# Reordering one turn of a chunked recurrence on TensorE: both groups step by step, one pair's grams later

### What does this kernel compute?

```python
def _attn_ref(r, k, v, w, a, b):
    B, H, S, D = r.shape                     # 4, 8, 768, 40
    state = np.zeros((B, H, D, D), dtype=np.float32)
    y = np.zeros_like(r)
    for t in range(S):
        y[:, :, t] = np.einsum('bhd,bhde->bhe', rt, state)
        Sa = np.einsum('bhde,bhe->bhd', state, at)
        state_decay = state * wt[:, :, None, :] - np.einsum('bhd,bhe->bhde', Sa, bt)
        state = state_decay + np.einsum('bhd,bhe->bhde', vt, kt)
    return y.astype(np.float32)

x = _moe_ref(attention output as 3072 x 320, w_gate, w_val, w_out)    # sigmoid(x Wg) * (x Wv), then Wo
return _moe2_ref(x, w1, w2, w3, w_out)                                # max(x W1, x W2, x W3), then Wo
```

### What was edited?

The list of one turn is rewritten: both groups go through each chain step back to back, with transposes and grams put between one step and the next. The grams of the prefetched pair (`ga`) move to the end of the turn and are then those of the pair four ahead. `inv` and `lab` stand together after `sa`. The part of the outputs that reads the state becomes a step of its own (`sr`), the increment waits for the sum alone (`sum_done`) instead of the scaled state, and one load of v is issued earlier in its turn.

```diff
@@ -39,24 +39,30 @@
 
 
 TURN = (
-    ("inv", 0), ("sa", 0), ("ga", 0), ("am", 1),
-    ("sa", 1), ("vt", 0), ("scan", 0),
-    ("t1", 0), ("ga", 1), ("vt", 1), ("scan", 1),
-    ("t1", 1), ("labc", 0),
-    ("low", 0), ("gr", 0), ("labc", 1), ("lab", 0),
-    ("low", 1), ("vt", 2), ("scale_a", 0),
-    ("t2", 0), ("y", 0), ("vt", 3), ("sid", 0),
-    ("t2", 1), ("scale_kb", 0),
-    ("inc", 0), ("gr", 1), ("sid", 1), ("kb", 0),
-    ("inc", 1), ("am", 0), ("kb", 1), ("scale_kb", 1),
-    ("y", 1), ("v", 0), ("kb", 2), ("kb", 3), ("v", 1),
+    ("sa", 0), ("sa", 1), ("sid", 1), ("labc", 0), ("labc", 1), ("inv", 0), ("lab", 0),
+    ("vt", 0), ("vt", 1), ("kb", 0),
+    ("t1", 0), ("t1", 1), ("scan", 0),
+    ("gr", 0),
+    ("low", 0), ("low", 1), ("scan", 1),
+    ("vt", 2), ("vt", 3),
+    ("t2", 0), ("t2", 1), ("scale_a", 0),
+    ("kb", 1), ("kb", 2), ("am", 0),
+    ("sid", 0), ("sr", 0), ("scale_kb", 0), ("scale_kb", 1),
+    ("y", 0), ("inc", 0),
+    ("ga", 0), ("am", 1),
+    ("inc", 1),
+    ("kb", 3), ("gr", 1),
+    ("sr", 1), ("v", 0), ("v", 1),
+    ("y", 1),
+    ("ga", 1),
 )
 LEAD_IN = (
-    ("ga", 0), ("am", 1), ("ga", 1), ("labc", 0), ("labc", 1), ("lab", 0), ("scan", 0), ("kb", 0), ("kb", 1), ("scan", 1),
-    ("scale_a", 0), ("am", 0), ("kb", 2), ("kb", 3), ("scale_kb", 0), ("scale_kb", 1), ("v", 0), ("v", 1),
+    ("labc", 0), ("labc", 1), ("lab", 0), ("kb", 0), ("kb", 1), ("scan", 0), ("scan", 1),
+    ("scale_a", 0), ("am", 0), ("kb", 2), ("kb", 3), ("scale_kb", 0), ("scale_kb", 1),
+    ("ga", 0), ("am", 1), ("ga", 1), ("v", 0), ("v", 1),
 )
-PAIR_OF = {"sa": 0, "t1": 0, "low": 0, "t2": 0, "inc": 0, "sid": 0, "vt": -1, "gr": -1, "y": -1, "v": 1,
-           "ga": 3, "kb": 3, "labc": 3, "scan": 4, "scale_a": 4, "scale_kb": 4}
+PAIR_OF = {"sa": 0, "t1": 0, "low": 0, "t2": 0, "inc": 0, "sid": 0, "vt": -1, "gr": -1, "sr": -1, "y": -1, "v": 1,
+           "kb": 3, "labc": 3, "ga": 4, "am": 4, "scan": 4, "scale_a": 4, "scale_kb": 4}
 
 
 def steps(turn):
@@ -70,13 +76,11 @@
             if turn % 2:
                 continue
             k = turn
-        elif name == "am":
-            k = turn + (3 if x == 1 else 4)
         else:
             k = turn + PAIR_OF[name]
         if not 0 <= k < PAIRS:
             continue
-        if name == "sid" and k == 0 or name == "inc" and k == PAIRS - 1:
+        if name in ("sid", "sr") and k == 0 or name == "inc" and k == PAIRS - 1:
             continue
         yield name, k, x
 
@@ -176,6 +180,7 @@
         ds_done = sem("ds_done")
         sum_done = sem("sum_done")
         s_done = sem("s_done")
+        sr_done = sem("sr_done")
         y_done = sem("y_done")
         y_kept = sem("y_kept")
 
@@ -239,13 +244,14 @@
             def turn(k):
                 if k + 5 < PAIRS:
                     load_a(k + 5)
+                if 1 <= k and k + 2 < PAIRS:
+                    load_v(k + 2)
+                if k + 5 < PAIRS:
                     load_w(k + 5)
                 if 1 <= k:
                     store(k - 1, 0)
                 if 1 <= k < PAIRS:
                     load_r(k, 0)
-                if 1 <= k and k + 2 < PAIRS:
-                    load_v(k + 2)
                 if k + 5 < PAIRS:
                     load_kb(k + 5)
                 if 1 <= k:
@@ -401,7 +407,7 @@
 
             def increment(k, g):
                 n = 2 * k + g
-                pe.wait_ge(s_done, n)
+                pe.wait_ge(sum_done, n)
                 pe.wait_ge(u2_kept, n + 1)
                 for s in group(g):
                     for h in (1, 0):
@@ -452,15 +458,21 @@
                               r_m[:, s, :, :], start=s % 4 == 0, stop=True, skip_group_check=True)
                 last.then_inc(pg_done, 1)
 
+            def state_outputs(k, g):
+                pe.wait_ge(y_kept, 2 * k + g)
+                pe.wait_ge(ld_r[g], 16 * k + 16)
+                pe.wait_ge(tr_kept, TR_USE["sid", k, g] + 1)
+                for s in group(g):
+                    for h in (1, 0):
+                        at = s % GS * PT
+                        last = mm(p_y[both(h), at:at + PT], s_rows[both(h), k % 2, s, :], r_m[both(h), s, h, :],
+                                  start=s % GS == 0, stop=True, skip_group_check=True)
+                last.then_inc(sr_done, 1)
+
             def outputs(k, g):
                 pe.wait_ge(y_kept, 2 * k + g)
                 if k > 0:
-                    pe.wait_ge(tr_kept, TR_USE["sid", k, g] + 1)
-                    for s in group(g):
-                        for h in (1, 0):
-                            at = s % GS * PT
-                            mm(p_y[both(h), at:at + PT], s_rows[both(h), k % 2, s, :], r_m[both(h), s, h, :],
-                               start=s % GS == 0, stop=True, skip_group_check=True)
+                    pe.wait_ge(sr_done, 2 * (k - 1) + g + 1)
                 pe.wait_ge(pg_kept, kept_g("gr", k, g))
                 for s in group(g):
                     for h in (1, 0):
@@ -496,6 +508,8 @@
                         gram_a(k, x)
                     elif name == "gr":
                         gram_r(k, x)
+                    elif name == "sr":
+                        state_outputs(k, x)
                     elif name == "y":
                         outputs(k, x)
 
```

### What does the profiler show before the change?

One profiled execution on the slowest core, in us unless ns is written; L12 is line 12 of the kernel. 1 busy time (PEld: TensorE's weight loads), 2 busy tenths in 40 slices (PEclk: granted clock), 3 DMA queues, 4 the chain that ended last, 5 costly groups with the idle time before them and its releaser, 6 DMA issues. The chain is left out here.

```text
span 1122.5 us, 25047 instructions
## 1 busy us (share of the span) xinstructions
PE 1025.4 (91%) x10832; PEld 887.4 (79%) x10832; DVE 489.1 (44%) x652; ACT 349.1 (31%) x636; POOL 231.1 (21%) x375
## 2 busy tenths in 40 slices
PE   3454999999999997899999999999997999999997
PEld 2354888898899896788888888888885888888886
DVE  6664587675473223552324223332225542333432
ACT  1232455554355432433222222222223211111111
POOL 0194849485764600000000000000000000000000
PEclk9565599998599979899999999999998999999999
DMA  4370154554242215730000200000002100000000
GB/s 138 92 214 18 48 152 136 137 139 120 69 113 82 84 45 125 187 96 1 29 1 20 63 1 1 0 0 0 0 0 65 44 24 24 1 24 12 12 23 23
DMA packets 46382, 66.31 MB, mean 59 GB/s; under 512 B 19308, under 2 KB 36204, under 8 KB 45036
## 3 DMA queue, kind: packets, MB, share of 16 engines
q1 hardware_dynamic: 46284, 64.87, 20.8%
HBM read 56.99 MB, written 7.86 MB: 58 GB/s over the span
## 5 line engine op out<-in xcount | busy, mean ns | idle before, releaser
L322 POOL TENSOR_TENSOR inv_step<-inv 128x30 f32<-128x30 f32 (+9 forms) x180 | 117.8, 655 | 140.0 <-DVE inv L579 126.4
L1032 DVE TENSOR_TENSOR hid<-gate,gbank 128x512 f32<-128x512 f32 x72 | 49.5, 687 | 203.6 <-ACT gate L978 203.6
L763 PE MATMUL mbank<-x_hi,w_hi 128*128 128x512 f32 x324 | 127.5, 393 | 6.7 <-DVE w_lo L1217 6.7
L763 PE MATMUL mbank<-x_hi,w_lo 128*128 128x512 f32 x324 | 126.9, 392 | 0.0
L330 POOL TENSOR_TENSOR inv<-inv,inv_step 128x30 f32<-128x30 f32 (+9 forms) x180 | 111.4, 619 | 14.1
L978 ACT ACTIVATE gate<-gbank 128x512 f32<-128x512 f32 x72 | 43.1, 598 | 225.9 <-PE gbank L763 225.9
L442 PE MATMUL bank<-a_m,lent_w 104*128 104x128 f32 x384 | 66.2, 343 | 38.6 <-ACT a_m L630 19.1
L442 PEld LDWEIGHTS bank<-a_m,lent_w 104*128 104x128 f32 x384 | 60.9, 249 | 41.2 <-issue 35.1
L763 PE MATMUL gbank<-x_hi,g_hi 128*128 128x512 f32 x216 | 84.9, 393 | 9.0 <-DVE v_lo L1012 9.0
L1234 DVE TENSOR_TENSOR hid<-hid,mbank 128x512 f32<-128x512 f32 x72 | 49.4, 687 | 96.9 <-PE mbank L763 93.5
L763 PE MATMUL mbank<-x_lo,w_hi 128*128 128x512 f32 x216 | 85.2, 394 | 0.0
(11 more groups left out here) (117 smaller groups left out, 1931.4 us busy)
## 6 DMA issues: line engine op xcount, KB each, us to landing
lent_w<-kb_in SPq DMA_DIRECT2D x12, 832.0 KB
vu_rows<-v_in SPq DMA_DIRECT2D x12, 832.0 KB, 6.9
r_m<-r_in SPq DMA_DIRECT2D x24, 416.0 KB
lent_x<-w_in SPq DMA_DIRECT2D x12, 429.8 KB
a_t<-a_in SPq DMA_DIRECT2D x12, 416.0 KB
x<-y_t SPq DMA_DIRECT2D x96, 40.0 KB
out<-o_sb SPq DMA_DIRECT2D x6, 640.0 KB, 3.2
lent_w<-moe_w SPq DMA_DIRECT2D x18, 128.0 KB, 2.3
```

Of the source, the lines that this page charges most:

```text
L322: product = nc.gpsimd.tensor_tensor(part, column, row, op=ALU.mult)
L763: last = mm(out, w, x, start=n == 0, stop=n == len(seq) - 1)
L1032: nc.vector.tensor_tensor(hid[:, m % 2, :], gate[:, m % 2, :], p_val[m % 2][:, :], op=ALU.mult).then_inc(hid_done, 1)
```

### How long did it take before?

| | |
|---|---|
| time, median of 3 runs | 1122.37 us (1117.6 to 1124.62) |
| the profiled execution: its own time, its span | 1124.26 us, 1122.5 us |
| PE busy, whole span | 1025.4 us (91%) |
| DVE, ACT, POOL busy | 489.1, 349.1, 231.1 us |
| mean granted TensorE clock | 0.925 |
| PE busy and clock, 150 to 200 us | 48.98 of 50 us, 1.00 |
| PE busy and clock, 250 to 300 us | 47.30 of 50 us, 0.72 |
| PE busy and clock, 500 to 1122 us (dense layers) | 609.15 of 622 us, 0.99 |

### Did it help?

Change in run time: +4.4%.

The changed kernel takes 1171.22 us (median of four; 1161.43 to 1192.66) against 1119.98 us for the kernel before, measured once more than in the table before: ratio 1.0436, 95% interval 1.0335 to 1.0537. Medians here are of all executions, while ratios leave out those in a slower state, such as the one of 1192.66 us, so the two do not divide out exactly. The profiled execution took 1171.23 us, with a span of 1169.5 us.

What follows compares the result with a forecast made beforehand. TensorE was taken to set the pace of the recurrence. Nine turns of 4.5 us (40 us) plus 5 us, less 5 us of old waits, on 1122 gave 1162 us; a few us for the clock made 1168, range 1118 to 1225.

Steps and rivals of the forecast that it cites:

- The wait at kb 0: Start of a turn: TensorE waits about 2.5 us for the PSUM bank that `vt` 0 filled, in each turn with `labc`.
- The second wait: Behind `t2`: `sr` 0 waits about 2 us for the copy of `sid` 0, which ScalarE reaches after `u2`, `kb`, `am`.
- The clock: In the recurrence: new gaps may cause more falls to the lower level, which halves the work's speed; a few us added.
- at the lower clock ScalarE keeps up and the waits vanish: In the recurrence: when the clock is low, ScalarE keeps pace with TensorE and the new waits disappear; no size given.
- The prediction's way to the other side: Recurrence: smaller gaps, timely inverses, no lower clock near 270 and 390 us; some 25 us back, about 1097 us; faster 0.14.

### Why the prediction came out right in its number and only partly in its reasons

**The main cause.** In the new order ScalarE's copies of `lab_rows` (2.54 us) stand ahead of the copy that frees the PSUM bank of the transposes, so TensorE stands idle for 2.5 us a turn in front of `kb` 0, the turn's first transpose of k and b (19.8 us in eight turns), and at seven of these eight waits the granted clock falls to 0.50. In the chain, from the first solve to the last output, idle time rose by 23.4 us and busy time, for 20 instructions fewer, by 24.4 us: together the 47.8 us by which it grew. Moving those copies behind the first solve's, and VectorE's plain scans ahead of its transpose of `lab_rows`, with TensorE's new order untouched, gave 1123.95 us, a ratio of 1.0 (0.9949 to 1.0051) to the kernel before, where the change had stood at 1.0436.

**The wait at kb 0 was right in place and size.** The prediction counted TensorE's way to `kb` 0 as 4 us, ScalarE's way to the freed bank as 6.5 us, and the wait as about 2.5 us in nine turns. The trace has 2.5 us in seven of eight turns (the first of the nine has no transposes ahead of `kb` 0), TensorE's way at 3.9 us and the bank free after 6.4 us. This came from adding up what each of the two engines has to do, in its own order, from the start of the turn: the copies' durations in the profile before were enough.

**The second wait was a misreading.** The prediction put some 2 us a turn in front of `sr` 0 (the part of the outputs that reads the state), which was said to need the copy of `sid` 0 (the transposed state) of the same turn. It does not: `sr` works on the pair before, whose state was copied one turn earlier. The changed kernel's timeline shows it:
```profile
208.04 0.81 PE L423 MATMUL bank<-ident,s_t 40*40 40x40 f32 x32 [0.89 <-ACT kb_rows L644]
...
208.68 1.07 PE L468 MATMUL bank<-r_m,s_rows 40*40 40x64 f32 x32
209.64 0.44 ACT L644 ACTIVATE s_rows<-bank 104x320 f32<-104x320 f32 x1
```
L468 is `sr`; it starts 0.96 us before the copy that it was said to wait for. What is there is 0.89 us ahead of `sid` 0 (L423), for the bank that `kb` 1 filled, 2.7 us in three turns. Nine turns of 2 us, 18 us, were counted.

**The clock was sized too small.** "A few us" (1162 to 1168) were put down for it; busy time in the chain grew by 24.4 us. The prediction also held that at the lower clock ScalarE keeps up and the waits vanish. In the trace the clock was back at 1.00 before the next `kb` 0 in seven of the eight turns, and the full 2.5 us wait stood there. The one wait that met the lower clock (at 0.50 from 158.5 to 168.8 us) was still 1.97 us long:
```profile
162.17 0.96 PE L431 MATMUL bank<-ident,lent_w 104*128 104x104 f32 x4 [1.97 <-ACT vu_t L644]
```
Two runs price the clock. With the wait filled by added matmuls of 4.63 us a turn, the kernel took 1144 us instead of 1171 and the clock in the chain was 0.96 instead of 0.79. With a wait of 3.05 us a turn put into the kernel before, whose order of TensorE's work is the old one, idle rose by 18.0 us and busy time by 18.6 us, and the kernel took 1159.14 us, ratio 1.0343 (1.0249 to 1.0437). So in both orders of work the chain grew by about twice the idle time that was added. Set against the waits themselves it varies: the chain grew by 36.6 us for 25.5 us of them in the old order, by 47.8 us for 19.8 us in the new.

The Trainium skill, page "TensorE: Matmul & The Clock Gate", section "A second HAM failure mode: psum-queue depth-cycling", describes a kernel whose matmul groups cycle through PSUM banks, where small idle times between the groups make the clock swing between its two levels and the loss is in throughput. The trace agrees in the swing: the wait here is for a PSUM bank too, and the grams behind it take 3.78 us at 0.50 instead of 2.02 us.

**Why the number fitted.** That it came so close was luck. The sum had 15 us too much for the second wait (18 against 2.7 us), which is most of the 17 us by which it overstated idle time (40 against 23.4 us), and 18 us too little for the clock (6 against 24.4 us); the misses cancelled. 1168 against 1171 is no proof of either term.

**What the change did gain.** The prediction's way to the other side was that the inverse comes in time and the falls of the clock near 270 and 390 us no longer occur. The first half is borne out: inside the chain of the changed kernel no wait for the inverse is left. The second is not: there the clock is at 0.50 from 264 to 285 us and from 377 to 401 us. Before, these waits stood ahead of the solve and of the grams behind it:
```profile
271.17 0.79 PE L377 MATMUL bank<-b_sb,inv_rows 32*32 32x40 f32 x32 [1.89 <-DVE inv_rows L584]
272.38 0.98 PE L442 MATMUL bank<-a_m,lent_w 104*128 104x128 f32 x3 [0.41 <-DVE ak L561]
```
and the clock, at 1.00 until then, fell at about 272 us (its mean from 270 to 275 us is 0.68) and was low until about 306 us, as the mean of 0.70 in this window of the kernel before shows:
```profile
300.00:310.00 10.00, 10.00 (x209) 8.95 (x208) 3.50 (x4) 3.03 (x7) 9.06 (x13) 0.70 0.10 13
```
In the kernel of 1123.95 us, with ScalarE's copies late and VectorE's scans early, idle time is 30.8 us against 12.2 before the change, and busy time 310.9 us against 332.7: it waits more often, in short pieces, and loses less to the clock. That the late inverses caused the falls of before was not tried alone, so it stays argued. So does the balance of gains and losses inside that tie.

### What carries over to other kernels?

When a list sets the order of several engines at once, count each engine's own work from a common start up to every shared buffer; the slower sum is the wait, and a dense TensorE order doesn't help if the engine that empties its banks has 2.5 us of unrelated copies first. Price a repeated idle of TensorE at its length plus what the clock takes behind it; here busy time rose by about as much as idle time did. Moving the culprit can stall a third engine (with ScalarE's copies late, VectorE came late and the grams waited 19.8 us for it), so look at the next wait after the one removed.

### What did the runs show of the hardware that was not expected?

Waits as short as 1.9 us (in the kernel before, at 269.3 to 271.2 us) stood right ahead of a fall of the clock to 0.50 that lasted some 34 us (272 to 306 us), while waits of 2.54 to 2.55 us in the changed kernel came with anything from 7 us at 0.50 (230 to 237 us) to 24 us (377 to 401 us), and a wait of 1.39 us before the change, at 214 us, with none. The length of the wait alone doesn't tell how long the lower clock lasts. And work that nobody needs can pay: 4.63 us of added matmuls a turn made the changed kernel 27 us faster.
